# Token rows of an attention stage: each fp32 product replaced by three fp32r products of high and low parts

### What is the reference?

```python
def _attn_ref(x, state):              # x: 8 batches, 8 heads, 512 tokens, 64; state: 8, 8, 32, 64
    scores = scale * np.matmul(x, state.transpose(0, 1, 3, 2))
    scores = scores - scores.max(-1, keepdims=True)
    a = np.exp(scores)
    a /= a.sum(-1, keepdims=True) + 1e-09
    xread = np.matmul(a, state)
    scores2 = scale * np.matmul(state, x.transpose(0, 1, 3, 2))
    ...
    sread = np.matmul(a2, x)
    return np.concatenate([xread, sread], axis=2)

def reference(...):
    x = attn_out.transpose(0, 2, 1, 3).reshape(B * S, H * D)
    x = _moe_ref(x=x, **moe_kwargs)
    return _moe2_ref(x=x, **moe2_kwargs)
```

### Which lines change?

ScalarE rounds the turned probabilities to fp32r (`p1_hi`), and VectorE's copy of them becomes a subtraction that gives the rest (`p1_lo`), so VectorE now waits for ScalarE there. `st_hi` and `st_lo` hold the same two parts of the state block; they are cleared by GpSimd, and filled once: `st_hi` by VectorE before the first batch, `st_lo` half by VectorE (`state_low`) between its operations of the first batch and half by GpSimd after it has scaled the first `prob2`. Each fp32 matmul of `token_rows` becomes three fp32r matmuls into the same bank. `st_x` stays for the transposes at the start.

```diff
@@ -128,11 +128,12 @@
         st_t = a2r.new("st_t", [P, B * NP, 2 * NS])
         s1 = a2r.new("s1", [P, NI, H * NS])
         prob1 = a2r.new("prob1", [P, 2, NI, H * NS])
-        p1_t = a2r.new("p1_t", [P, NI, NG, P])
+        p1_hi = a2r.new("p1_hi", [P, NI, NG, P], F32R)
         prob2 = a2r.new("prob2", [P, NG, S])
         p2_t = a2r.new("p2_t", [P, NI, H * NS])
 
-        st_x = a3r.new("st_x", [P, B * NG, 4 * D + E])
+        st_x = Region(SLOTS + 16 * KB, 16 * KB).new("st_x", [P, B * NG, 4 * D])
+        st_hi = a3r.new("st_hi", [P, B * NG, 4 * D + E], F32R)
         sread_t = a3r.new("sread_t", [P, NP, B * NS])
         x_t = a4r.new("x_t", [P, 2, KD, P])
         strow = a4r.new("strow", [P, NST, DM])
...
@@ -148,6 +149,8 @@
         ones_r = a5r.new("ones_r", [P, P], F32R)
         oh_b = a5r.new("oh_b", [P, NT, P], F32R)
         oh_a = a5r.new("oh_a", [P, NT, MT + 1], F32R)
+        st_lo = Region(at["oh_b"][0], at["oh_b"][1]).new("st_lo", [P, B * NG, 4 * D + E], F32R)
+        p1_lo = Region(at["oh_a"][0], at["oh_a"][1]).new("p1_lo", [P, NI, NG, P], F32R)
         io_b = a5r.new("io_b", [P, P])
         io_a = a5r.new("io_a", [P, 48])
         io_m = a5r.new("io_m", [P, 48])
...
@@ -592,6 +594,13 @@
                 pool.iota(tokrow[32 * q:32 * q + 32, NX:NT], pattern=[[4 * T, NST]], base=S + q * T - 256,
                           channel_multiplier=1, allow_small_or_imprecise_dtypes=True).then_inc(consts, 1)
 
+            pool.wait_ge(consts, N_CONST)
+            for k, part in enumerate((st_hi, st_lo)):
+                if k:
+                    pool.wait_ge(consts, N_CONST + 1)
+                pool.memset(part[:, :, :].bitcast(F32), 0.0).then_inc(consts, 1)
+            pool.wait_ge(consts, N_CONST + 2)
+
             def settle():
 
                 pool.sem_inc(settled, 1)
...
@@ -623,6 +632,17 @@
                 for g in range(NG):
                     pool.tensor_scalar(prob2[:, g, :], prob2[:, g, :], sm2["rec2"][:, g:g + 1], 1.0,
                                        ALU.mult, ALU.mult).then_inc(pr2, 1)
+                if fixed(b, 0):
+                    pool.wait_ge(pr2, NG)
+                    for q in range(2, 4):
+                        pool.wait_ge(st_high, q + 1)
+                        if q == 3:
+                            pool.wait_ge(st_low_p, 1)
+                        pool.tensor_tensor(st_lo[32 * q:32 * q + 32, :, D * q:D * q + D],
+                                           st_n[32 * q:32 * q + 32, :, :],
+                                           st_hi[32 * q:32 * q + 32, :, D * q:D * q + D].bitcast(F32),
+                                           ALU.subtract).then_inc(st_low_p, 1)
+                    pool.wait_ge(st_low_p, 2)
 
             batches(pool, step)
 
...
@@ -814,6 +834,10 @@
                     s1_copy(b, 1)
                     hi_chunk0(b, par)
                 if old:
+                    for k in range(2):
+                        act.wait_ge(at_ps, 2 * (b - 1) + (k + 1))
+                        act.activation(p1_hi[:, 2 * k:2 * k + 2, :, :].rearrange("p i g s -> p (i g s)"),
+                                       bank[6 + k][:, :], ACT.Copy).then_inc(at_hi, 1)
 
                     act.wait_ge(sr_ps, b)
                     for q in range(2):
...
@@ -1139,6 +1163,9 @@
                     t.then_inc(at_ps, 1)
 
             def token_rows(o, par, more):
+                if fixed(o, 0):
+                    pe.wait_ge(st_low, 2)
+                    pe.wait_ge(st_low_p, 2)
                 for i in range(NI):
                     pe.wait_ge(at_sb, 2 * o + (i // 2 + 1))
                     if i >= 2 or not more:
...
@@ -1146,8 +1173,10 @@
                     if i == 1:
                         pe.wait_ge(sr_sb, 2 * o + 2)
                     for g in range(NG):
-                        t = mm(row_banks(i)[:, g, 0:4 * D + E], p1_t[:, i, g, :],
-                               st_x[:, bass.ds(o * NG + g, 1), :].rearrange("p m n -> p (m n)"), True, True)
+                        for p_, x_ in ((p1_hi, st_hi), (p1_hi, st_lo), (p1_lo, st_hi)):
+                            t = mm(row_banks(i)[:, g, 0:4 * D + E], p_[:, i, g, :],
+                                   x_[:, bass.ds(o * NG + g, 1), :].rearrange("p m n -> p (m n)"),
+                                   p_ is p1_hi and x_ is st_hi, p_ is p1_lo)
                     t.then_inc(xr_ps, 1)
 
             def step(b, par):
...
@@ -1392,6 +1421,10 @@
             dve.reciprocal(en1["iv"][:, :], en1["iv"][:, :]).then_inc(prep_v, 1)
             dve.wait_ge(prep_v, 6)
             dve.tensor_scalar(emb_sb[:, :], emb_sb[:, :], en1["iv"][:, 0:1], None, ALU.mult).then_inc(prep_v, 1)
+            dve.wait_ge(consts, N_CONST + 1)
+            for q in range(4):
+                dve.tensor_copy(st_hi[32 * q:32 * q + 32, :, D * q:D * q + D],
+                                st_n[32 * q:32 * q + 32, :, :]).then_inc(st_high, 1)
             dve.wait_ge(prep_p, 5)
             dve.tensor_copy(en_t[:, :, :].rearrange("p k e -> p (k e)"), bank[7][:, 0:KD * E]).then_inc(prep_v, 1)
 
...
@@ -1434,6 +1467,13 @@
                 if not fixed(o, 0):
                     dve.wait_ge(pr1, o)
                 dve.reciprocal(sm["rec1"][:, :], sm["sum1"][:, :]).then_inc(sum1, 1)
+
+            def state_low(q):
+
+                dve.wait_ge(st_high, q + 1)
+                dve.tensor_tensor(st_lo[32 * q:32 * q + 32, :, D * q:D * q + D], st_n[32 * q:32 * q + 32, :, :],
+                                  st_hi[32 * q:32 * q + 32, :, D * q:D * q + D].bitcast(F32),
+                                  ALU.subtract).then_inc(st_low, 1)
 
             def step(b, par):
                 new, old = not fixed(b, B), not fixed(b, 0)
...
@@ -1456,17 +1496,22 @@
                     dve.tensor_scalar(sm2["bias2"][:, :], sm2["max2"][:, :], -SCALE, None, ALU.mult).then_inc(max2, 1)
                 if old:
                     for k in range(2):
-                        dve.wait_ge(at_ps, 2 * o + (k + 1))
+                        dve.wait_ge(at_hi, 2 * o + (k + 1))
                         if not fixed(o, 0):
                             dve.wait_ge(xr_ps, o * NI)
-                        dve.tensor_copy(p1_t[:, 2 * k:2 * k + 2, :, :].rearrange("p i g s -> p (i g s)"),
-                                        bank[6 + k][:, :]).then_inc(at_sb, 1)
+                        dve.tensor_tensor(p1_lo[:, 2 * k:2 * k + 2, :, :].rearrange("p i g s -> p (i g s)"),
+                                          bank[6 + k][:, :],
+                                          p1_hi[:, 2 * k:2 * k + 2, :, :].rearrange("p i g s -> p (i g s)").bitcast(F32),
+                                          ALU.subtract).then_inc(at_sb, 1)
 
                     dve.wait_ge(w_high, o + 1)
                     dve.tensor_tensor(w_lo[:, 0, bass.ds(o, 1), :, :].rearrange("p c a f -> p (c a f)"),
                                       w_raw[:, 0, bass.ds(o, 1), :, :].rearrange("p c a f -> p (c a f)"),
                                       w_hi[:, 0, bass.ds(o, 1), :, :].rearrange("p c a f -> p (c a f)").bitcast(F32),
                                       ALU.subtract).then_inc(w_low, 1)
+                if fixed(b, 0):
+                    dve.wait_ge(consts, N_CONST + 2)
+                    state_low(0)
                 if new:
                     dve.wait_ge(exp2, 2 * b + 2)
                     dve.tensor_scalar(sm2["sum2"][:, :], sm2["sum2"][:, :], 1e-9, None, ALU.add).then_inc(sum2, 1)
...
@@ -1484,8 +1529,12 @@
                     dve.tensor_copy(sumsq[:, bass.ds(o * NI, NI)], ss4[:, :]).then_inc(ssq_c, 1)
                 if fixed(b, 0):
                     dve.wait_ge(prep_p, 6)
-                    dve.tensor_copy(st_x[:, :, 4 * D:4 * D + E],
-                                    bank[6][:, 0:B * NG * E].rearrange("p (m e) -> p m e", e=E)).then_inc(prep_v, 1)
+                    tail = bank[6][:, 0:B * NG * E].rearrange("p (m e) -> p m e", e=E)
+                    dve.tensor_copy(st_hi[:, :, 4 * D:4 * D + E], tail).then_inc(st_high, 1)
+                    dve.wait_ge(st_high, 5)
+                    dve.tensor_tensor(st_lo[:, :, 4 * D:4 * D + E], tail, st_hi[:, :, 4 * D:4 * D + E].bitcast(F32),
+                                      ALU.subtract).then_inc(prep_v, 1)
+                    state_low(1)
 
             batches(dve, step)
 
```

More of the change, by code:

```diff
@@ L239, in build @@
         part_high = [sem(f"part_high{a}") for a in range(2)]
-        w_tmp = sem("w_tmp")
         w1_high = sem("w1_high")
-        w_pool = sem("w_pool")
         prep_v = sem("prep_v")
@@ L253, in build @@
         pr1 = sem("pr1")
-        at_ps, at_sb = sem("at_ps"), sem("at_sb")
+        at_ps, at_hi, at_sb = sem("at_ps"), sem("at_hi"), sem("at_sb")
+        st_high, st_low, st_low_p = sem("st_high"), sem("st_low"), sem("st_low_p")
         xr_ps, xr_sb = sem("xr_ps"), sem("xr_sb")
```

### What did one profiled run look like?

How to read it: one execution, slowest core, us unless ns; L and a number is a source line. 1 busy time by engine, 2 the same in 40 slices (tenths; PEclk the granted TensorE clock), 3 DMA queues, 4 the chain that set the end, 5 groups by cost and what they waited for, 6 DMA issues and landing times.

```text
span 1477.1 us, 24911 instructions
## 1 busy us (share of the span) xinstructions
PE 1441.4 (98%) x8094; PEld 1300.0 (88%) x8095; DVE 732.5 (50%) x1329; ACT 529.4 (36%) x935; POOL 245.9 (17%) x317
## 2 busy tenths in 40 slices
PE   8999999999999999988999999999999999999998
PEld 8888878888888888878998999899889989998996
DVE  3777753336476354325544455355445544544451
ACT  5555422225365353323223323332333233223322
POOL 3333233232323322021002001200120020000000
PEclk9999899999999999998999999999999999999999
DMA  5564664436596584324747574668447664747684
GB/s 115 144 164 134 214 193 148 140 139 224 195 332 219 182 279 151 122 86 157 269 154 294 201 284 167 228 228 306 173 176 256 250 251 141 269 180 263 232 317 142
DMA packets 112264, 299.83 MB, mean 203 GB/s; under 512 B 44680, under 2 KB 56456, under 8 KB 102928
## 3 DMA queue, kind: packets, MB, share of 16 engines
q1 hardware_dynamic: 92224, 232.04, 45.1%
q0 software_dynamic: 14592, 56.64, 11.3%
q10 hardware_dynamic: 5328, 9.70, 1.8%
HBM read 240.66 MB, written 57.67 MB: 202 GB/s over the span
## 4 chain that ended last, share of the span: by engine, by line
PE 89%; ACT 3%; DVE 3%; issue 2%; DMA 1%; POOL 1%; ACTq 0%; DVEq 0%; POOLq 0%
PE banks L1016 50%; PE banks L1318 33%; PE banks L1234 2%; PE banks L1223 1%; PE banks L1297 1%; DMA wst<-wsp 1%; PE banks L1078 1%; ACT w_hi L880 1%; POOL prob L624 1%; PE banks L1063 1%; ACT prob L832 1%; PE banks L1137 0%; DVE xo_lo L1682 0%; PE banks L1116 0%; ACT xo_hi L942 0%
## 5 line engine op out<-in xcount | busy, mean ns | idle before, releaser
L1318 PE MATMUL banks<-xo_hi,wst 128*128 128x384 f32 (+1 forms) x2016 | 489.9, 327 | 3.0 <-DVE xo_lo L1682 2.4
L1318 PEld LDWEIGHTS banks<-xo_hi,wst 128*128 128x128 f32 x2016 | 357.4, 189 | 4.0 <-issue 2.5
L1318 PE MATMUL banks<-xo_lo,wst 128*128 128x384 f32 (+1 forms) x1008 | 328.8, 326 | 0.0
L1016 PE MATMUL banks<-ost,ht_hi 128*128 128x512 f32 x816 | 252.6, 391 | 0.0
L1318 PEld LDWEIGHTS banks<-xo_lo,wst 128*128 128x128 f32 x1008 | 190.5, 189 | 0.2
L1016 PEld LDWEIGHTS banks<-ost,ht_hi 128*128 128x128 f32 x816 | 152.0, 188 | 30.6
L1016 PE MATMUL banks<-ost,ht_lo 128*128 128x512 f32 x408 | 159.0, 390 | 0.0
L1688 DVE TENSOR_TENSOR ht_lo<-hall,ht_hi 128x768 fp32r<-128x768 f32 (+1 forms) x72 | 65.8, 914 | 142.9 <-ACT ht_hi L967 142.7
L722 POOL DMA_INDIRECT yg<-ys,pos_i x29 | 36.9, 1273 | 562.8 <-PE banks L1297 492.6
L967 ACT ACTIVATE ht_hi<-hall 128x768 fp32r<-128x768 f32 (+1 forms) x72 | 58.2, 808 | 164.0 <-PE banks L1016 164.0
L1016 PE MATMUL banks<-w_hi,hid_hi 128*128 (+1 forms) x296 | 115.3, 389 | 1.0 <-issue 1.0
(11 more groups left out here) (214 smaller groups left out, 2086.2 us busy)
## 6 DMA issues: line engine op xcount, KB each, us to landing
wst<-wsp SPq DMA_DIRECT2D x72, 1792.0 KB, 7.4
ost<-osp SPq DMA_DIRECT2D x72, 512.0 KB, 5.5
raw_a<-in_moe_w SPq DMA_DIRECT2D x48, 256.0 KB, 5.5
raw_b<-in_moe_w SPq DMA_DIRECT2D x48, 256.0 KB, 6.2
wsp<-pre_h POOLq DMA_DIRECT2D x24, 448.0 KB
wsp<-pre POOLq DMA_DIRECT2D x24, 448.0 KB, 3.8
ys<-yrow ACTq DMA_DIRECT2D x37, 256.0 KB, 3.1
x_in<-in_x SPq DMA_DIRECT2D x32, 256.0 KB, 4.4
```

The lines of the kernel that those rows point to most:

```text
L1016: return pe.matmul(o, lhs, rhs, start=start, stop=stop)
L1318: m = pe.matmul(bank[s0 + to][:, 0:n], wst[c % 3][:, kt, h, wop, :], x_[:, xop_, kt, 0:n], start=start and kt == 0 and h == 0 and x_ is xo_hi,
```

### How long did it take before?

| | |
|---|---|
| median of three executions | 1476.68 us (1473.87 to 1478.23) |
| profiled execution, its own time | 1478.65 us |
| profiled execution, span | 1477.1 us |
| TensorE matmuls busy | 1441.4 us, 98% |
| VectorE busy | 732.5 us, 50% |
| ScalarE busy | 529.4 us, 36% |
| GpSimd busy | 245.9 us, 17% |
| share of the chain that ended last | TensorE 89%, ScalarE 3%, VectorE 3% |
| granted TensorE clock | 0.99 |

### What happened to the run time?

New time over old: 1.0040, so close to no change.

| | before | after |
|---|---|---|
| median | 1477.55 us (9 executions) | 1484.27 us (9 executions, 1480.21 to 1485.78) |
| ratio after to before | | 1.0040, 95% interval 1.0025 to 1.0055 |
| profiled execution, span | 1477.1 us | 1482.4 us |

The account below looks back on a forecast made before the run. TensorE and ScalarE were taken to alternate, neither TensorE alone binding. Seven steps change by about 0, the last gains 0.6 us, state parts are hidden: 1476.7 - 0.6, predicted as 1476.0 us, range 1469 to 1481 us.

Parts of the forecast that it names:

- That little of the saved TensorE time is on the path: Token products: of about 10 us less TensorE work, little counts; ScalarE's 3.0 us from first to third copy stays.
- The rival that TensorE paces the batches: All batches: TensorE sets the pace, the whole 10 us comes back, 1467 us; faster by over 0.3% had chance 0.2.
- The delay ahead of the products: Before each batch's token products: ScalarE's rounding, then VectorE's subtraction end near 105.95 us, not 105.68, 0.3 us later.
- What the first tile saves: First token tile of each batch: its two products shrink from 1.07 to 0.75 us, 0.3 us earlier.
- The fp32 price: Token products before the change: eight fp32 products take 4.28 us a batch, 0.53 us each.
- The fp32r price: Token products after the change: three fp32r matmuls of 264 columns take about 0.38 us, eight triples 3.0 us.
- The net of a step: Seven steps of the batch loop: 0.3 us gained and 0.3 us lost, a change of about 0 each.
- That the low parts of the state are hidden: Making the state's parts costs nothing: VectorE idles 9.7 us before 20.58 us, low parts fall into later idle time.
- The last batch: Last step, without exponentials between its copies: gains about 0.6 us, 1.2 saved and 0.6 waited.

### Why was the prediction wrong?

The prediction said 1476.0 us, no change, and the kernel took 1484.27 us, 0.4% more. The main cause is that VectorE's subtraction now waits for ScalarE's rounding pass: it makes TensorE's token products start 0.49 us later in each step, and the faster products give back only 0.13 us. A kernel that starts the products on the rounded high parts, and waits for VectorE only with the last third of a tile, took 1479.31 us, 5.0 us less; the pass alone, put into the kernel before, made that one 5.9 us slower. The second cause is one subtraction of VectorE beside GpSimd in the first batch, 2.6 us at the start.

**That little of the saved TensorE time is on the path: right.** ScalarE's chain of copies and exponentials, from the first tile's copy to the next batch's transposes, took 3.00 us in a step before and 3.00 us after, while the products had become shorter. The rival that TensorE paces the batches, with 10 us to gain, is out: the stage became longer while the products became shorter.

**The delay ahead of the products: mis-sized, 0.3 us foretold, 0.49 us measured.** The sum put ScalarE's 0.6 us and VectorE's 0.65 us end to end behind the first half of the turned probabilities, near 104.5 us, and had the products begin when VectorE's first half was done. (These three numbers give 105.75 us, not the 105.95 us that it wrote, so the delay worked out from them was only 0.1 us.) It left out what passes between one engine's end and the next one's start, and it took half of two overlapping VectorE operations for the length of one. The first operation of each engine in the same step after the change:

```profile
107.28 0.60 ACT L839 ACTIVATE p_hi<-banks 128x512 fp32r<-128x512 f32 x1 [2.41 <-PE banks L1161]
...
108.01 0.69 DVE L1502 TENSOR_TENSOR p_lo<-banks,p_hi 128x512 fp32r<-128x512 f32 x1 [0.81 <-ACT p_hi L839]
```

ScalarE began 0.64 us behind the first transpose. VectorE began 0.73 us behind ScalarE, whose operation takes 0.60 us, and TensorE 0.84 us behind VectorE, whose operation takes 0.69 us: 0.13 and 0.15 us more than the work at these two hand-overs. Before, the products waited only for TensorE's own work ahead of them.

**What the first tile saves: mis-sized, 0.3 us foretold, 0.13 us measured.** The fp32 price of 0.53 us a product was the 4.28 us of all eight divided by eight, and that stretch holds TensorE's waits for ScalarE's copies. Without a wait an fp32 product took 0.44 us: it has two matmul records, and in the last batch of the kernel before they start 0.22 us apart (at 154.76 and 154.98 us). The fp32r price was right: the products follow each other at 0.12 us, 0.36 us for three. So the change saves 0.08 us a product and not 0.15 us, or 0.16 us for the two of a tile; up to ScalarE's copy the first tile took 1.22 us before and 1.09 us after. For all eight batches that is 5 us of TensorE work (an estimate from these two prices) and not the 10 us of the prediction.

**The net of a step was thus +0.36 us and not 0.** The mean step went from 16.83 to 17.21 us. Starting the products early brought it to 16.65 us, 0.18 us below before: about what the shorter first tile gives once the delay is gone.

**That the low parts of the state are hidden: wrong for one of them.** The steps ahead of the first batch were hidden, as said. But VectorE's second subtraction (1.44 us, both inputs in SBUF) fell beside GpSimd's two scalings of the second softmax's probabilities, which TensorE waits for: they took 2.32 in place of 1.36 us, all of it in the second one, which began while VectorE was subtracting:

```profile
24.85 0.69 POOL L633 TENSOR_SCALAR prob<-prob,sm_rec 128x512 f32<-128x512 f32 x1 [2.13 <-DVE sm_rec L1521]
...
25.51 1.65 POOL L633 TENSOR_SCALAR prob<-prob,sm_rec 128x512 f32<-128x512 f32 x1
```

TensorE's wait grew from 1.16 to 2.15 us, and the granted clock behind it fell to its lower level, 1.2 GHz, with a mean of 0.57 from 27 to 31 us. Moving that one subtraction brought 1.36 us, a wait of 1.20 us and full clock, and the first token products came 2.6 us earlier; leaving out all four brought the same. The Trainium skill, page "SBUF — State Buffer", section "Who interferes with whom", says that a VectorE instruction with two SBUF inputs contends with a GpSimd instruction that reads SBUF, because its second input comes through a read interface that the two share, and it calls the lock on what they share exclusive. The trace agrees: 0.96 us were added to GpSimd's 1.36, and the second scaling ended at 27.16 us, after VectorE's subtraction had at 26.61 us.

**The last batch: mis-sized, 0.6 us of gain foretold, 0.15 us of loss measured.** The prediction had 1.2 us saved in the products and 0.6 us waited ahead of them. The batch has no exponentials between its copies, and from its first product to the routing's first matmul it took 9.14 us before and 8.65 us after: 0.49 us saved, where the two prices above give 0.6 us. From the start of its turning to its first product it took 1.43 us before and 2.07 us after: 0.64 us waited.

**The sum from the traces.** From the embedding's transposes to the last batch's first token product it is 134.30 us before and 140.16 us after, +5.86: 3.02 us up to the first token products, of which the collision is 2.6 us, and 2.84 us in the seven steps that follow. The medians say +6.7 us, the interval of the ratio 3.7 to 8.1 us. What stays open are some 2 us either way behind that stage: all seven profiles have a stretch at half clock in the routing of tokens to experts or just behind it, and where it falls and how long it lasts differ. From the last batch's first token product to the end of the span it took 1322.7 us before, 1323.6 us after, and 1321.0 to 1325.4 us in the experiments. No run shows what places it.

**What the granted clock adds to the medians.** Over 26 executions of the kernel before, the time falls by about 1.0 us for each 0.001 of mean granted clock. An estimate by that slope sets the mean of each kernel's executions to the clock of the kernel before that was measured with it. The four kernels whose first product waits for ScalarE and then VectorE lie above the kernel before by it: the changed kernel by 4.0 us, the same without the low state parts by 3.9 us, the kernel before with ScalarE's pass alone by 4.2 us, and the changed kernel with one subtraction moved by 2.7 us, each give or take about 1 us. The two whose products start on the high parts lie within 0.5 us of it. So the wait for ScalarE and VectorE is the main cause at equal clock as well. What the collision costs the medians beyond that can't be told apart from the clock.

### What carries over to other kernels?

Replacing one engine's copy by two engines in a row costs each hand-over besides the work, so count where the next engine starts, not where the last one ends, and let the consumer begin with the part that is ready first. Price an operation from a stretch without waits: a group's length divided by its count holds the waits inside. Work put into an engine's idle time can still slow its neighbour; look at what runs beside it on GpSimd, and whether TensorE waits for that.

### What did the runs show of the hardware?

- 128 by 128 fp32r matmuls of 264 columns follow each other every 0.12 us at full clock, weight loads included (starts at 109.07, 109.18, 109.30 us).
- GpSimd's work slows VectorE too: a VectorE operation of 128 by 32 on a scalar, 0.18 us before, took 1.22 us beside GpSimd's subtractions in the kernel after, and 1.78 us in the one with the low part moved.
- A wait of TensorE of 2.15 us in the first steps was followed by a stretch at half clock in both kernels that had it; waits of 1.16 to 1.27 us at the same place, in the five others, were not.
- An fp32 product of 128 by 128 against 264 columns shows as two matmul records 0.22 us apart, 0.44 us in all without a wait; the three fp32r matmuls that replace it take 0.36 us.
- A stretch at half clock between 10 and 16 us appeared in four of the seven profiles and not in the three others, kernels with the same start among both; it moves the first steps by 1.4 us (the embedding's transposes began near 20.0 or at 18.7 us).
